# Moving loads, the split of x and one scan inside the stages of a fused recurrence and two-layer kernel

### What does this kernel compute?

```python
for t in range(S):
    y[:, :, t] = np.einsum('bhd,bhde->bhe', rt, state)
    Sa = np.einsum('bhde,bhe->bhd', state, at)
    state_decay = state * wt[:, :, None, :] - np.einsum('bhd,bhe->bhde', Sa, bt)
    state = state_decay + np.einsum('bhd,bhe->bhde', vt, kt)
...
x = np.ascontiguousarray(attn_out.transpose(0, 2, 1, 3)).reshape(B * S, H * D)
h = x @ w_in
r = np.maximum(h, 0.0)
g = r * r
return (g @ w_out).astype(np.float32)
...
p = domain_probs / (domain_probs.sum(-1, keepdims=True) + 1e-09)
for e in range(E):
    h = np.maximum(x @ w1[e], 0.0)
    out += p[:, e:e + 1] * (h @ w2[e])
```

### Which lines change?

- `load_last(j+1)` (r, v) moves from the head of stage j to behind `update(j, 0)`, and its transfer also waits for that update (`ts_done`) where j+1 >= 3.
- `load_keys(j+3)` moves from before `update(j, 1)` to behind `lanes(j+2)`.
- `split_x` becomes `split_x_high` (ScalarE, now ahead of `solve(j, 0)`) and `split_x_low` (VectorE, now ahead of `scale(j+2, 0)`); both stood behind `update(j, 0)`. The first `up` of a block waits for the high part first, does the four matmuls that need nothing else, and waits for the low part ahead of the fifth.
- `scan(j+2, 0)` moves from behind `right_sides(j, 0)` to the end of stage j-1, ahead of its last piece (stage 2 keeps its own).

```diff
                 if following:
-                    load_last(j + 1)
                     for part in range(2, len(CHUNKS_INV)):
                         invert(j + 1, part)
                 right_sides(j, 0)
                 if ahead:
-                    scan(j + 2, 0)
+                    if j == 2:
+                        scan(j + 2, 0)
                     reciprocal(j + 2, 0, 0)
                 between()
+                if new_block:
+                    split_x_high(j // 2 - 1)
                 solve(j, 0)
                 if ahead:
                     reciprocal(j + 2, 0, 1)
+                if new_block:
+                    split_x_low(j // 2 - 1)
+                if ahead:
                     scale(j + 2, 0)
                 between()
                 update(j, 0)
-                if new_block:
-                    split_x(j // 2 - 1)
+                if following:
+                    load_last(j + 1)
                 if ahead:
                     scan(j + 2, 1)
                 between()
...
                 solve(j, 1)
                 if ahead:
                     save_blocks(j + 2)
-                if j + 3 < NJ:
-                    load_keys(j + 3, 0)
-                    load_keys(j + 3, 1)
                 between()
...
                 attend(j, 1)
                 if ahead:
                     lanes(j + 2)
+                if j + 3 < NJ:
+                    load_keys(j + 3, 0)
+                    load_keys(j + 3, 1)
                 between()
...
                 if following:
                     corner_last(j + 1)
+                if j + 3 < NJ:
+                    scan(j + 3, 0)
                 between()
...
-            def up_bank(i, u, uf, f, hi, lo, tail, cols):
+            def up_bank(i, u, uf, f, hi, lo, tail, cols, rest=None):
...
+                if rest:
+                    pairs = tuple(pairs[n] for n in (0, 2, 3, 5, 1, 4, 6, 7))
                 for n, (lhs, rhs) in enumerate(pairs):
+                    if rest and n == 4:
+                        pe.wait_ge(xb_lo, rest)
                     t = pe.matmul(bank[i][:, :], lhs, rhs, start=n == 0, stop=n == len(pairs) - 1)
...
+                begins = f == 0 and g % UNITS == 0
                 if f == 0:
                     pe.wait_ge(up_lo, g + 1)
-                    if g % UNITS == 0:
-                        pe.wait_ge(xb_lo, blk + 1)
+                if begins:
+                    pe.wait_ge(xb_hi, blk + 1)
...
                 if j >= 2:
                     sp.wait_ge(y_done, chunk(j - 2, 1) + 1)
+                if j >= 3:
+                    sp.wait_ge(ts_done, chunk(j - 1, 0) + 1)
```

More of the change, by code:

```diff
@@ L259, in order @@
                   load_x=nothing,
-                  split_x=nothing, up=nothing, down=nothing, square=nothing, end_a=nothing, unit_first=nothing,
+                  split_x_high=nothing, split_x_low=nothing, up=nothing, down=nothing, square=nothing, end_a=nothing, unit_first=nothing,
                   first_unit=nothing, load_xs=nothing, split_xs=nothing):
@@ L523, in order @@
                 if n == 1:
-                    split_x(NS - 1)
+                    split_x_high(NS - 1)
+                    split_x_low(NS - 1)
                 if n % 8 == 0 and n < 32:
@@ L766, in up @@
                 i = take(banks_u)
+                begins = f == 0 and g % UNITS == 0
                 if f == 0:
                     pe.wait_ge(up_lo, g + 1)
-                    if g % UNITS == 0:
-                        pe.wait_ge(xb_lo, blk + 1)
+                if begins:
+                    pe.wait_ge(xb_hi, blk + 1)
                 up_bank(i, U1B[g % 2], UB_F, f, XB_hi[blk % 2], XB_lo[blk % 2], XB_tail[blk % 2],
-                        slice(0, BT)).then_inc(up_b, 1)
+                        slice(0, BT), blk + 1 if begins else None).then_inc(up_b, 1)
                 banks_u.free[i] = gf_b, at + 1
@@ L942, in split_down, with split_x_low @@
                                   u[:, :, 0:256].bitcast(F32), ALU.subtract).then_inc(down_lo, 1)
-            def split_x(blk):
+            def split_x_low(blk):
                 m = blk % 2
@@ L1024, in _ @@
                   update=update, attend=attend, output=output, split_up=split_up, split_down=split_down,
-                  split_x=split_x, square=square, down=down, end_a=end_a, split_xs=split_xs, own=own, invert=invert)
+                  split_x_low=split_x_low, square=square, down=down, end_a=end_a, split_xs=split_xs, own=own, invert=invert)
             dve.drain().then_inc(ended_b, 1)
@@ L1168, in split_down, with split_x_high @@
                 act.activation(u[:, :, 0:256], U2R[g % 2][:, :, DM + 64:2 * DM], ACT.Copy).then_inc(down_hi, 1)
-            def split_x(blk):
+            def split_x_high(blk):
                 m = blk % 2
@@ L1233, in _ @@
                   right_sides=right_sides, solve=solve, update=one_bank, attend=two_banks, output=output,
-                  split_up=split_up, split_down=split_down, split_x=split_x, square=square, down=down, end_a=end_a,
+                  split_up=split_up, split_down=split_down, split_x_high=split_x_high, square=square, down=down, end_a=end_a,
                   first_unit=first_unit, split_xs=split_xs)
```

### What did one profiled run look like?

The page is one execution under the profiler, slowest core; times in us unless marked ns, Lnnn a source line. Parts: engine busy times, 40 slices in busy tenths (PEclk is TensorE's granted clock), DMA queues, the critical chain, the costliest instruction groups (busy, mean ns, idle before and its releaser), DMA issues.

```text
span 1519.8 us, 37351 instructions
## 1 busy us (share of the span) xinstructions
PE 1387.9 (91%) x16320; PEld 1195.5 (79%) x16320; DVE 777.6 (51%) x1137; ACT 486.6 (32%) x861; POOL 411.2 (27%) x787
## 2 busy tenths in 40 slices
PE   3188799899899988999989999999999999999999
PEld 2177677677677777778777889999889999899898
DVE  7836637768667576554576433333333333333333
ACT  1032344444544544454464212121211212121111
POOL 0526447547528357350020201010010101010000
PEclk9996699999999999999999999999999999999999
DMA  5545563774755745552544401000010101000012
GB/s 146 132 93 121 147 153 88 185 172 102 188 134 133 186 120 142 125 135 75 158 136 114 130 1 39 0 23 17 1 39 1 38 1 38 1 1 1 1 48 57
DMA packets 169349, 130.04 MB, mean 86 GB/s; under 512 B 118884, under 2 KB 141924, under 8 KB 168164
## 3 DMA queue, kind: packets, MB, share of 16 engines
q1 hardware_dynamic: 137380, 92.93, 24.4%
q10 hardware_dynamic: 31808, 34.74, 8.6%
HBM read 107.19 MB, written 20.45 MB: 84 GB/s over the span
## 4 chain that ended last, share of the span: by engine, by line
PE 68%; DVE 12%; DMA 6%; issue 5%; POOL 4%; ACT 3%; SPq 2%; DVEq 0%; ACTq 0%; POOLq 0%
PE bank L751 30%; PE bank L759 21%; PE bank L791 5%; DVE CI L857 2%; POOL PROD L1293 2%; POOL LU L1295 2%; PE bank L795 1%; DVE KBT L868 1%; PE bank L583 1%; DVE CT L848 1%; DMA U1R<-in_wb 1%; PE bank L570 1%; DVE GM L915 1%; PE bank L688 1%; PE bank L634 1%
## 5 line engine op out<-in xcount | busy, mean ns | idle before, releaser
L759 PE MATMUL bank<-UC,HH 128*128 128x320 f32 x1536 | 345.5, 309 | 0.0
L1249 ACT ACTIVATE HH<-bank 128x512 fp32r<-128x512 f32 x192 | 114.3, 598 | 524.3 <-PE bank L751 524.3
L751 PE MATMUL bank<-XC_hi,UC 128*128 128x512 f32 x768 | 270.4, 393 | 1.7 <-DVE HL L1066 1.7
L1066 DVE SCALAR_TENSOR_TENSOR HL<-bank,HH 128x512 fp32r<-128x512 f32 x192 | 132.1, 691 | 254.6 <-ACT HH L1249 254.4
L759 PEld LDWEIGHTS bank<-UC,HH 128*128 128x128 f32 x1536 | 258.7, 188 | 2.0
L759 PE MATMUL bank<-UC,HL 128*128 128x320 f32 x768 | 237.2, 309 | 0.0
L1313 POOL TENSOR_TENSOR UC<-RAWC,UC 128x352 fp32r<-128x352 f32 x64 | 62.7, 1016 | 636.5 <-ACT UC L1217 636.5
L1045 DVE SCALAR_TENSOR_TENSOR X<-bank,P,X 128x320 f32<-128x320 f32 x168 | 92.5, 551 | 171.6 <-PE bank L759 171.6
L751 PEld LDWEIGHTS bank<-XC_hi,UC 128*128 128x128 f32 x768 | 144.2, 188 | 32.9 <-DVE HL L1066 1.9
L1293 POOL TENSOR_TENSOR PROD<-LN,LU 128x30 f32<-128x30 f32 (+4 forms) x330 | 160.7, 487 | 25.9
L1295 POOL TENSOR_TENSOR LU<-LU,PROD 128x30 f32<-128x30 f32 (+4 forms) x330 | 156.8, 475 | 25.9
(11 more groups left out here) (112 smaller groups left out, 2587.7 us busy)
## 6 DMA issues: line engine op xcount, KB each, us to landing
U1R<-in_wb ACTq DMA_DIRECT2D x46, 384.0 KB, 3.4
U2R<-in_wb ACTq DMA_DIRECT2D x46, 320.0 KB, 3.8
RAWC<-in_wc SPq DMA_DIRECT2D x8, 1408.0 KB, 6.2
KBT<-in_kb SPq DMA_DIRECT2D x24, 416.0 KB
RV<-in_rv SPq DMA_DIRECT2D x12, 832.0 KB
VU<-in_vn SPq DMA_DIRECT2D x12, 640.0 KB
LN<-blocks_scratch SPq DMA_DIRECT2D x24, 256.0 KB, 4.7
CT<-in_w SPq DMA_DIRECT2D x24, 211.2 KB
```

The costliest lines, as they stand in the source:

```text
L751: t = pe.matmul(bank[i][:, :], lhs, rhs, start=n == 0, stop=n == len(pairs) - 1)
L759: t = pe.matmul(bank[i][:, 0:DM], g[:, f, cols], wt, start=f == 0 and n == 0, stop=f == n_f - 1 and n == 2)
L1066: dve.scalar_tensor_tensor(out=HL[step % 2][:, f, :], in0=bank[i][:, :], scalar=0.0, in1=HH[step % 2][:, f, :].bitcast(F32), op0=ALU.max, ...
L1249: act.activation(HH[step % 2][:, f, :], bank[i][:, :], ACT.Relu).then_inc(hh_c, 1)
```

### What were the times without the change?

| what | value |
|---|---|
| median of the timed runs | 1526.53 us (1526.36 to 1529.23) |
| the profiled execution | 1521.63 us, its span 1519.8 us |
| TensorE matmul busy | 1387.9 us, 91% of the span |
| VectorE busy | 777.6 us, 51% |
| ScalarE busy | 486.6 us, 32% |
| GpSimd busy | 411.2 us, 27% |
| chain that ended last | PE 68%, DVE 12%, DMA 6%, issue 5%, POOL 4%, ACT 3% |
| stage shown below: the decays for a later stage (CT) issued | 392.06 us |
| same stage: x read back (XRAW) issued at 394.19, median to landing | 6.9 us |

### What did the forecast say?

TensorE was taken as the bound, so only its waits could shrink: minus 10.2, minus 2 and plus 2 us, about minus 10, of which minus 8 was expected to be kept. Forecast 1518.5 us, range 1512 to 1525.5.

### Faster or slower?

The edit saved 1.4% of the run time.

The changed kernel took 1504.09 us, the median of four runs (1501.62 to 1504.25), beside 1526.44 us (1521.82 to 1529.23) for the kernel before: a ratio of 0.9863 with a 95% interval of 0.9834 to 0.9892, so 1.37% or 20.9 us less. The span of the profiled execution fell from 1519.8 to 1502.4 us, 17.4 us; the profiled execution of before (1521.63 us) was one of its shorter ones.

The account below looks back on a forecast made before the run.

Parts of the forecast that it names:

- the wait for the low part of x: TensorE's wait for the low part of x, in five even stages, goes as a whole: minus 10.2 us.
- the scan: At the stage head VectorE is held by ScalarE's weight splits, so little of the scan's 1.43 us is passed on.
- the hold of r and v: Moves transfers that no wait of TensorE in the rows read names; only relieves the reading of x, with no gain counted.
- Moving the keys: Loads of keys go behind the lanes; this only relieves the reading of x, with no gain counted.
- later squares: Squares behind the scaling come about 1.2 us later in even stages, counted as plus 2 us over five.
- a fifth of 10.7 us: Of TensorE's waits for scaled keys and the split of down weights, 10.7 us, about a fifth goes: minus 2 us.
- The strongest way to the other side: Scan at a stage's end waits for decays, squares about 2 us late in eight stages: plus 16 us, 1533 us.

### Why was the prediction wrong?

The prediction gave 1518.5 us with a range of 1512 to 1525.5; the kernel took 1504.09. It had the direction and the bound right, and the wait for the low part of x went as it said. It sized the scan and the hold of r and v far too small, and had no term for the granted clock.

**What the gain is made of.** TensorE's matmuls bound the kernel before and after. The 20.9 us come from three parts that add up: x split ahead of the solve and the scaling (9.8 us when it was made alone; 5.2 us when it alone was taken out of the change), the first scan of a stage (the decays that VectorE prepares for a later stage) made in the stage before (7.0 and 8.9 us), and r and v held until the first update (3.5 and 7.6 us). The three made alone sum to 20.3 us. Moving the keys gave nothing that the runs can show: with them put back the kernel took 1502.18 us. The intervals are about plus or minus 0.2 to 0.4%, or 3 to 6 us, so the order of the three is not settled. The scan is clear of the noise both ways; the split is clear when made alone, and not when taken out; the hold is clear when taken out, and not when made alone (ratio 0.9977, 0.9950 to 1.0004).

**Waits and clock.** The same gain can be cut another way. Span times (1 minus the granted clock) is the time that a run lost at half clock. It averages 44.1 us over nine runs of the kernel before and 36.8 us over the four of the whole change (standard error 1.3 each), so 7.3 us less; the rest of the span fell by 13.1 us. With only the scan put back the rest grew by 9.6 us and the clock lost no more (35.0 us): the scan is worth waits. With the split alone it is the other way round: 6.0 us of clock and 3.2 us of the rest. That fewer waits bring the clock back is likely, and no run here separates the two.

**The split of x: the wait as foretold, the size near by luck.** The step was that the wait for the low part, 10.2 us over five even stages, goes as a whole, since ScalarE was idle for 3.54 us ahead of the solve's copies, with 2 us given back by later squares. The wait did go to none, and ScalarE's high split ran in that idle time (401.86 to 403.4 us, the copies at 403.49). What was given back sat elsewhere and was more: with the split alone TensorE's waits rose from 11.1 to 14.9 us for the keys and from 4.9 to 6.4 us for the down weights, and only from 0.7 to 1.4 us for squares. So the waits give 4.9 us and not 8; that the time fell by 9.8 us is luck for the prediction, as about 6 us of it are time at half clock, which its sum did not have.

**The scan: this step failed.** The prediction said that little of the scan's 1.43 us is passed on, because VectorE is held by ScalarE's weight splits at the head of a stage, and it counted a fifth of 10.7 us, 2 us in all. That was read from one even stage, where it holds: there VectorE waited 1.51 us for ScalarE before and 1.86 us after. In the odd stages, which the prediction did not look at (stage 5 is the one read here), VectorE has no such gap: in the kernel before, it ran from 344.32 to 370.2 us without idling, and TensorE waited for the down weights (0.8 us) and the keys (1.3 us) near the end of that run. With only the scan put back, the waits for keys and down weights rose from 10.0 and 6.8 us to 16.7 and 10.4 us, 10.9 us of delay in four odd stages and 0.8 us in the even ones, and the kernel took 1512.53 us, 8.9 us more than the whole change.

**The hold of r and v: this step failed.** The prediction gave it nothing, as no wait of TensorE that it had picked out names those transfers. But the same view of waits had rows with "issue" in place of a releaser: TensorE idle, and nothing in the profile that ended it. The longest, in the kernel before:

```profile
PE bank L648 <- issue: 3.3, 1, 3.3
```

Traces of ten kernels, four without the hold and six with it, place these stalls (us, at the same step of the program each time):

| kernel | down pieces, head of stage 5 | solve, stage 7 | right sides, stage 9 | update, stage 10 |
|---|---|---|---|---|
| before | 0.5 | 1.9 | 3.3 | 1.2 |
| scan alone | 1.3 | 3.2 | 2.9 | 1.5 |
| split of x alone | 1.3 | 2.8 | 2.6 | 1.0 |
| change without the hold | 1.7 | 2.2 | 2.9 | 1.6 |
| each of six with the hold | 0 to 0.2 | 0 | 0 | 0 |

The kernel before around the one of 3.3 us (busy of PE, PEld, DVE, ACT, POOL; granted clock; share of the DMA engines; GB/s):

```profile
580.00:585.00 5.00, 4.69 (x120) 4.01 (x120) 1.55 (x3) 3.36 (x7) 4.14 (x12) 1.00 1.02 270
585.00:588.00 3.00, 0.55 (x18) 0.43 (x15) 2.86 (x4) 0.04 (x1) 2.67 (x5) 0.85 0.90 216
588.00:594.00 6.00, 5.16 (x54) 3.85 (x57) 3.95 (x4) 1.59 (x3) 5.13 (x11) 0.51 0.27 94
```

r and v, 1472 KB in two transfers, were issued at 578.04 us. They fill the DMA engines while TensorE goes through the 64 short matmuls of the right sides with their weight loads, from 583.6 us on. The stall begins 2.0 us into them, at 585.6 us, and the clock granted in the 6 us behind it is 0.51, so half speed (1.2 of 2.4 GHz). In the whole change this step and the next took 3.7 and 1.6 us less, 5.3 us for a stall of 3.3. With the hold the transfer falls later, mostly on long matmuls.

The four places together (343 to 347, 467.5 to 474.5, 584 to 593.5 and 649.5 to 654.3 us in the kernel before, the same matmuls in every trace) took 25.2 to 26.9 us in the four kernels without the hold and 13.7 to 14.2 us in the six with it, about 11.5 us less. Part of that came back where r and v now travel: the scores of stages 5 and 9 (359.5 to 363.5 and 605 to 609 us in the kernel before) took 7.9 us together in the four without the hold, 7.9 to 13.0 us in five of the six with it, and 16.0 us in the whole change. So in the whole change these six places, half clock behind them included, explain 3.4 us of the 7.6 that the hold was worth there, and the rest is not placed.

That the stall is a late fetch of instructions is argued, not shown. In the traces a packet of 16 KB of the queue of kind "instruction" (129 packets, 2.11 MB) begins within 1 us of the start of ten of the sixteen stalls in the table, where 27% of the stretch lies that near to one; it lasts about 1.2 us, no longer than elsewhere. A full DMA and short matmuls alone do not make a stall: at 580.3 to 581.6 us of the kernel before, 64 short matmuls ran at a DMA share of 1.03 without one. The Trainium skill, Runtime: NRT & Kernel Launch, section Instruction fetch mechanics, says that instructions are refilled in blocks of 16 KiB by a DMA queue of the engine's own, at a cost that is mostly hidden. The size of the packets agrees; here, at full DMA engines and short matmuls, it was not hidden, if these stalls are that.

Not all such stalls go. One of 1.5 to 3.1 us at the right sides of stage 6 stands in eight of the ten, in three without the hold and in five with it. The whole change has one of 2.2 and one of 2.1 us at the scores of stages 5 and 9, behind the place where r and v now travel, and so have three more of the six with the hold, of 0.6 to 2.1 us; the four without it have none there. Over the ten whole stages the stalls without a releaser sum to 16.8, 14.2, 14.4 and 16.0 us in the kernels without the hold and to 8.8, 8.3, 11.0, 14.7, 10.0 and 15.1 us in those with it, so this sum hardly separates the change without the hold (16.0) from the whole change (15.1). The time lost at half clock in a single trace says little by itself: it varies from 15.4 to 32.6 us over the ten.

**The strongest way to the other side** that the prediction named was that the scan at a stage's end waits for the decays and makes squares late. It came once and not eight times: in the changed trace VectorE waited 6.2 us for decays, up to 223.6 us, with the scan at the end of stage 2, and nowhere else in the whole stages.

**What the whole sum lacked** was about 13 us (8.0 us forecast, 20.9 measured): 5 to 7 us of scan, which the prediction had sized at 2 us, and 4 to 8 us of hold, which it had sized at nothing. The clock, for which it had no term, is in these figures and not beside them.

### What carries over to other kernels?

When two kinds of stage alternate, read the engine that feeds the bound in both. An instruction moved out of a run without gaps can shorten every wait at the end of the run by up to its own length; in front of a gap it is worth little. Here a scan of 1.4 us was in the first case in odd stages (10.9 us over four) and in the second in even ones (0.8 us in all). A sum of waits is not the whole price either: the split alone gained more by the clock (6.0 us) than by its waits. Waits without a named releaser deserve a look at the DMA share beside them: a large transfer that nobody waits for may still be worth placing away from stretches of many short instructions.

### What did the runs show of the hardware?

- With a DMA share of 0.88 to 1.00 in the 4 us ahead, TensorE stood still for 0.5 to 3.3 us at the same four places in all four kernels that had the 1472 KB transfer there, and for at most 0.2 us in the six that had moved it behind them (in stage 9, issued 5.6 us ahead of the right sides in the kernel before and 8.4 us behind their start in the whole change). At another place with a full DMA (1.03) and 64 short matmuls it did not stand still.
- Behind seven of the eight stalls of 1.9 to 3.3 us at the solve of stage 7 and the right sides of stage 9 the granted clock was half for 3.4 or 6.8 us (0.51 over 588 to 594 us before; 1.00 at the same step with the transfer moved); behind the eight of 0.5 to 1.7 us at the other two places it was not. The Trainium skill, TensorE: Matmul & The Clock Gate, section "What's actually happening", names the same two levels, 1.2 and 2.4 GHz, and the traces show no other.
- TensorE's wait for the turned inverse at the end of stage 2 was 3.4 to 9.0 us in six kernels with the loads of keys ahead of its fetch on the queue and 0 to 1.3 us in four with them behind; with the keys alone put ahead the kernel took no longer (1502.18 against 1504.09 us).
